# Shifting the next chunk's attention by one step in the first chunk of an mLSTM and two-block feed-forward kernel

## The diff under test

In the first chunk the attention of chunk 1 runs one step later: group k goes with step k + 1 of the first block, the last but one comes behind the first block's last output product, and the last group behind the first triple of the second block. The upkeep of the state (`keep`, `update_state`) moves with it, `c_hi` and `c_lo` go from triple 0 to triple 1, and `normalisers` from triple 1 to triple 2. Pieces 3 and 4 are loaded ahead of `stack_state`, piece 4 goes from GpSimd to VectorE and piece 9 from VectorE to GpSimd. In the opening the rows of the scores get a third buffer (in `hid`), and their transfers are issued one group earlier.

```diff
-        loads_beside = [[3], [4, 5], [], [6], [7], [8], [9], [10]]
+        loads_beside = [[3, 4], [], [5], [6], [7], [8], [9], [10]]
...
-        hi_beside1 = [[], [3], [4, 5], [], [6], [7], [8], [9, 10]]
+        hi_beside1 = [[3], [4], [5], [], [6], [7], [8], [9, 10]]
         hi_beside2 = [[11, 12], [13], [14, 15], [16], [], []]
-        lo_beside1 = [[], [3], [5], [], [6], [7], [8], [9]]
+        lo_beside1 = [[3], [4], [], [5], [6], [7], [8], []]
         lo_beside2 = [[11], [], [15], [], [], []]
-        pool_within = [4]
-        pool_behind = [10, 12, 13, 14, 16]
-        pool_pieces = pool_within + pool_behind
+        pool_behind = [9, 10, 12, 13, 14, 16]
+        pool_pieces = pool_behind
...
+        def first_rows(k):
+            return qk_s[:, k % 3] if k % 3 < 2 else hid
+        def opening(c):
+            return isinstance(c, int) and c == 0
+        def lag(c):
+            return 1 if opening(c) else 0
...
             for k in range(2, QUADS):
-                first_quad(k)
+                if k + 1 < QUADS:
+                    load_rows(k + 1)
+                load_keys(0, k)
...
                 if first:
+                    for n in loads_beside[0]:
+                        load_piece(n)
                     for k in range(2):
                         load_fading(c + 1, k)
                     load_decay(c + 1, 2)
-                    for n in loads_beside[0]:
-                        load_piece(n)
                     stack_state(c)
                     load_stack(c + 1, 2)
                     load_decay(c + 1, 3)
-                    for n in loads_beside[1]:
-                        load_piece(n)
...
# TensorE, body
-                        if more and not ahead:
-                            attend(c + 1, i - 1, True)
-                    elif more:
+                        if more and not ahead and i > lag(c):
+                            attend(c + 1, i - 1 - lag(c), True)
+                    if more and i == lag(c):
                         scores_ready(c + 1, 0)
                         for h in range(HQ):
                             score(c + 1, 0, h)
+                if opening(c):
+                    keep(c + 1, QUADS - 2)
                 block1_out(c, AB_TILES - 1)
-                if more:
+                if opening(c):
+                    attend(c + 1, QUADS - 2, True)
+                elif more:
                     if not final(c + 1):
                         keep(c + 1, QUADS - 1)
                     attend(c + 1, QUADS - 1, False)
                 for j in range(M_TILES):
                     hidden_triple(c, j)
+                    if opening(c) and j == 0:
+                        keep(c + 1, QUADS - 1)
+                        attend(c + 1, QUADS - 1, False)
                     if j >= 1:
                         block2_out(c, j - 1)
...
# ScalarE, body, behind the eight steps
+                if opening(c):
+                    q_hi(c + 1, QUADS - 1)
+                    k_hi(c + 1, QUADS - 1)
+                    quad_acts(c + 1, QUADS - 1)
...
-                    if more and j == 0 and not final(c + 1):
+                    if more and j == lag(c) and not final(c + 1):
                         c_hi(c + 1)
...
# VectorE, body, behind the eight steps
-                if more:
+                if opening(c):
+                    weigh(c + 1, QUADS - 2)
+                    evacuate(c + 1, QUADS - 3)
+                    q_lo(c + 1, QUADS - 1)
+                    k_lo(c + 1, QUADS - 1)
+                    update_state(c + 1, QUADS - 2)
+                elif more:
                     weigh(c + 1, QUADS - 1)
                     evacuate(c + 1, QUADS - 2)
...
                 for u in range(3):
                     x1_lo(u)
-                if more:
+                if opening(c):
+                    weigh(c + 1, QUADS - 1)
+                    evacuate(c + 1, QUADS - 2)
+                elif more:
                     if not final(c + 1):
                         update_state(c + 1, QUADS - 1)
                     evacuate(c + 1, QUADS - 1)
                 for j in range(M_TILES):
                     hidden_max(c, AB_TILES + j)
                     hidden_lo(c, AB_TILES + j)
+                    if opening(c) and j == 0:
+                        update_state(c + 1, QUADS - 1)
+                        evacuate(c + 1, QUADS - 1)
...
-                    if more and j == 1:
+                    if more and j == 1 + lag(c):
                         normalisers(c + 1)
```

More of the change, by code:

```diff
@@ L156, in build @@
         quad_in = [s["quad_in0"], s["quad_in1"]]
+        first_in = [sem(f"first_in{i}") for i in range(3)]
         rows_in = [s["rows_in0"], s["rows_in1"]]
@@ L340, in decay_loaded @@
             past = not isinstance(c, int) or c > 1 or k > 4
-            return once_loaded(c, k) - (16 * (2 - k % 2) if past else 0)
+            return once_loaded(c - 1, k) - (16 * (2 - k % 2) if past else 0)
+        def first_rows(k):
[4 more added lines that the diff above has]
+            return 1 if opening(c) else 0
         def once_loaded(c, k):
@@ L437, in load_decay, with load_rows @@
                 sp.dma_start(decay(c, k), phi_d[c, k].partition_broadcast(P)).then_inc(landed, 16)
[L439 to L447, removed]
+            def load_rows(k):
+                if k == 2:
+                    sp.wait_ge(s["warm_ok"], 2)
+                if k >= 2:
+                    sp.wait_ge(s["scored"], max(k - 2, 1))
+                sp.dma_start(first_rows(k)[0:DIM].rearrange("r a n -> r (a n)"), qkT[0, k, 0:DIM, :]).then_inc(first_in[k % 3], 16)
             def load_stack(c, k):
@@ L550, in _ @@
             sp.wait_ge(s["zero_ok"], 1)
-            load_rows(0, 0, DIM)
+            load_rows(0)
             load_keys(0, 0)
@@ L554, in _ @@
             load_w3(1)
-            first_quad(1)
+            load_rows(1)
+            load_keys(0, 1)
             load_values(0, 1)
@@ L560, in _ @@
             load_decay(0, 2)
+            load_rows(2)
             load_decay(0, 3)
             for k in range(2, QUADS):
-                first_quad(k)
+                if k + 1 < QUADS:
+                    load_rows(k + 1)
+                load_keys(0, k)
                 load_values(0, k)
@@ L732, in _ @@
                 set_ones(1, k)
-                if k == 3:
-                    for n in pool_within:
-                        piece_lo(pool, n)
             for n in pool_behind:
@@ L751, in mm, with model_product @@
                 return pe.matmul(o, l, r, start=start, stop=stop)
-            def model_product(dst, hi, lo, rem, cols, x, hi_ready=None, lo_ready=None, count=0):
+            def model_product(dst, hi, lo, rem, cols, x, hi_ready=None, lo_ready=None, count=0, rem_piece=None):
                 if hi_ready is None:
@@ L760, in model_product @@
                         mm(dst[:], hi[:, t, cols], x[:, t, 1, :], False, False)
+                    if rem_piece is not None:
+                        piece_done(pe, rem_piece)
                     mm(dst[:], rem[:, cols], x[:, 2, 0, :], False, False)
@@ L822, in first_scores @@
                 slot = k % 2
-                pe.wait_ge(quad_in[slot], once_loaded(0, k))
+                pe.wait_ge(first_in[k % 3], 16 * (k // 3 + 1))
+                if k % 3 == 2:
+                    pe.wait_ge(s["warm_ok"], 2)
                 wait(pe, s["weighted"], k)
@@ L826, in first_scores @@
                     hs = slice(h * L, (h + 1) * L)
-                    last = mm(sbank[:, hs], k_s[0:Z_ROWS, slot, hs], q_s[0:Z_ROWS, slot, hs], True, True)
+                    last = mm(sbank[:, hs], first_rows(k)[0:Z_ROWS, 0, hs], first_rows(k)[0:Z_ROWS, 1, hs], True, True)
                 last.then_inc(s["scored"], 1)
@@ L890, in hidden_pair @@
                     n = 2 * i + side
-                    if side == 1 and keeping and i > 1 and not (isinstance(c, int) and c == 0):
+                    if side == 1 and keeping and i > 1 and not opening(c):
                         keep(c + 1, i - 1)
@@ L897, in hidden_pair @@
                         ring_freed(pe, c, n - 2)
+                    late = n == AB_TILES and isinstance(c, int) and c == 0
                     model_product(ring[n % 2], ab_hi, ab_lo, ab_rem, ab_cols(side, i), xT,
-                                  *((s["x_hi"], s["x_ok"], 3 * c) if n == 0 else ())).then_inc(s["ring_full"], 1)
-                if keeping and (i == 1 or isinstance(c, int) and c == 0):
-                    keep(c + 1, i - 1)
+                                  *((None, None, 0, N_AB - 1) if late else ()), *((s["x_hi"], s["x_ok"], 3 * c) if n == 0 else ())).then_inc(s["ring_full"], 1)
+                if keeping and opening(c):
+                    if i >= 2:
+                        keep(c + 1, i - 2)
+                elif keeping and i == 1:
+                    keep(c + 1, 0)
             def block1_out(c, i):
@@ L1055, in body @@
                     if isinstance(c, int) and c == 0 and i == AB_TILES // 2:
```

(30 more changed lines are left out.)

## The program it belongs to

```python
for t in range(S):
    m_new = np.maximum(f_gate[:, :, t] + m, i_gate[:, :, t])
    f_stab = np.exp(f_gate[:, :, t] + m - m_new)
    i_stab = np.exp(i_gate[:, :, t] - m_new)
    C = f_stab[..., None, None] * C + i_stab[..., None, None] * np.einsum('bhd,bhe->bhde', vt, kt)
    n = f_stab[..., None] * n + i_stab[..., None] * kt
    y[:, :, t] = sigmoid(o_gate[:, :, t]) * (C @ qt) / np.maximum(np.abs(n . qt), 1.0)
x = (x @ w1) * (x @ w2) @ w3 @ w_out                       # d_ff 1024
out = np.maximum(np.maximum(x @ w1, x @ w2), x @ w3) @ w_out  # d_ff 768
```

## The kernel as it stood

| what | value |
|---|---|
| time, median of 3 | 675.71 us (673.66 to 676.66) |
| profiled execution: its own time / span | 674.67 us / 673.0 us |
| TensorE (PE) matmul busy | 658.3 us, 98% |
| VectorE busy | 419.1 us, 62% |
| ScalarE busy | 291.2 us, 43% |
| GpSimd busy | 126.9 us, 19% |
| DMA, mean rate | 121 GB/s |
| chain that ended last | PE 87%, DMA 6%, DVE 2% |

### Profiler output for the unedited kernel

The page is one execution under the profiler, slowest core; times in us unless marked ns, Lnnn a source line. Parts: engine busy times, 40 slices in busy tenths (PEclk is TensorE's granted clock), DMA queues, the critical chain, the costliest instruction groups (busy, mean ns, idle before and its releaser), DMA issues.

```text
span 673.0 us, 10869 instructions
## 1 busy us (share of the span) xinstructions
PE 658.3 (98%) x3427; PEld 545.2 (81%) x3427; DVE 419.1 (62%) x690; ACT 291.2 (43%) x585; POOL 126.9 (19%) x165
## 2 busy tenths in 40 slices
PE   8999799999999999999999999999999999999997
PEld 6798688778888888888888888888888888888785
DVE  7699488776677746677756578755667745422423
ACT  1777455632654432555432555432545422322211
POOL 4443243334123003132103032102032100000000
PEclk9999899999999999999999999999999999999999
DMA  7887766555466235455225345216355211100001
GB/s 226 275 268 204 187 166 173 148 165 162 132 151 151 59 106 149 119 141 148 72 92 163 119 128 151 85 68 176 91 142 143 83 64 38 39 1 0 1 1 39
DMA packets 54469, 81.21 MB, mean 121 GB/s; under 512 B 6154, under 2 KB 29898, under 8 KB 54434
## 3 DMA queue, kind: packets, MB, share of 16 engines
q1 hardware_dynamic: 53906, 80.06, 42.4%
q10 hardware_dynamic: 528, 0.70, 0.3%
HBM read 69.96 MB, written 7.55 MB: 115 GB/s over the span
## 4 chain that ended last, share of the span: by engine, by line
PE 87%; DMA 6%; DVE 2%; SPq 2%; issue 1%; ACT 1%; POOL 0%; DVEq 0%; ACTq 0%; POOLq 0%
PE ring L751 52%; PE acc L751 23%; PE ybank L751 6%; PE sbank L751 3%; PE tbank L751 2%; DMA c_st<-c_first 1%; DMA qk_s<-in_qkT 1%; DMA vn_s<-in_vn 1%; DMA stage<-in_wout 1%; DMA n_all<-n_d 1%; DMA w1o_raw<-in_wout 1%; SPq L536 1%; DVE mx_rem L395 0%; POOL decay_s L703 0%; ACT gm L1090 0%
## 5 line engine op out<-in xcount | busy, mean ns | idle before, releaser
L751 PE MATMUL ring<-x1T,mx_hi 128*128 128x512 f32 x432 | 151.5, 391 | 2.0 <-DVE hid L1469 1.3
L751 PE MATMUL ring<-xT,ab_hi 128*128 128x512 f32 x384 | 138.8, 402 | 0.1
L1090 ACT ACTIVATE gm<-hid 128x512 fp32r<-128x512 f32 x84 | 53.1, 632 | 178.9 <-DVE hid L1473 118.2
L1454 DVE TENSOR_TENSOR gm<-hid,gm 128x512 fp32r<-128x512 f32 x84 | 66.9, 796 | 59.1 <-ACT gm L1090 58.6
L751 PE MATMUL acc<-gm,wp 128*128 128x512 f32 x384 | 98.1, 398 | 0.4 <-DVE gm L1454 0.4
L751 PEld LDWEIGHTS ring<-x1T,mx_hi 128*128 128x128 f32 x432 | 81.0, 188 | 20.4 <-issue 2.2
L703 POOL TENSOR_TENSOR decay_s<-decay_s,causal 128x512 f32<-128x512 f32 x38 | 55.3, 1454 | 213.1 <-DMA decay_s<-phi_d 205.3
L1090 ACT ACTIVATE left<-ring 128x512 f32<-128x512 f32 x84 | 50.1, 597 | 90.6 <-PE ring L751 90.6
L751 PEld LDWEIGHTS acc<-gm,wp 128*128 128x128 f32 x384 | 70.9, 188 | 16.4 <-issue 0.5
L751 PEld LDWEIGHTS ring<-xT,ab_hi 128*128 128x128 f32 x384 | 72.4, 189 | 14.5 <-issue 0.2
L751 PE MATMUL ring<-x1T,mx_lo 128*128 128x512 f32 x216 | 84.1, 389 | 0.0
(11 more groups left out here) (180 smaller groups left out, 956.1 us busy)
## 6 DMA issues: line engine op xcount, KB each, us to landing
qk_s<-in_qkT SPq DMA_DIRECT2D x40, 480.0 KB, 7.2
decay_s<-phi_d SPq DMA_DIRECT2D x38, 256.0 KB, 3.7
vn_s<-in_vn SPq DMA_DIRECT2D x48, 84.0 KB, 4.5
w_raw<-in_w3T SPq DMA_DIRECT2D x7, 512.0 KB, 5.6
e_s<-e_d SPq DMA_DIRECT2D x40, 82.0 KB
y_d<-y_t SPq DMA_DIRECT2D x40, 80.0 KB
out_y<-stage SPq DMA_DIRECT2D x11, 256.0 KB, 2.2
xT<-r_d SPq DMA_DIRECT2D x35, 80.0 KB
```

What stands on the lines that cost most here:

```text
L751: return pe.matmul(o, l, r, start=start, stop=stop)
L1090: return act.activation(o, i, ACT.Copy)
L1454: dve.tensor_tensor(gm[:, i % 2, 1, :], hid[:, i % 2, :], f32(gm[:, i % 2, 0, :]), ALU.subtract).then_inc(s["gm_ok"], 1)
```

## Forecast, written ahead of the run

The prediction took TensorE to bound the kernel and summed -6.4 us removed, +2 for group 7's preparation, +4.7 for the piece chain and +3 for the later normalisers to +3.3 us: 679.0 us, range 670.0 to 684.0.

## Measured

Slower: a run takes 1.5% more time than it did.

The changed kernel takes 684.78 us (median of 4, 684.54 to 688.2) against 676.18 us before: ratio 1.0147, 95% interval 1.0105 to 1.0188. It is slower by 8.6 us; the time lies 0.8 us above the top of the forecast's range.

The account below looks back on a forecast made before the run.

Parts of the forecast that it names:

- the side: Whole kernel: slower, by 3.3 us; chances slower by over 0.5% 0.45, within 0.5% 0.25, faster by over 0.5% 0.30.
- The gain of 6.4 us, from the wait for the copied state and the lower clock behind it: First block: TensorE's 4.9 us wait for the copied state and 1.5 us of lower clock in the first attend are removed.
- The opening gives nothing.: Opening: no gain, as TensorE is busy there nearly throughout.
- What gives it back is the second block of this chunk.: Second block of the first chunk: the gain of 6.4 us is given back there, for a sum of +3.3 us.
- 2 us for the preparation of group 7 between the blocks: Behind the first block: ScalarE and VectorE must prepare group 7 before the block's result can be copied, costing 2 us.
- The chain from the evacuation of group 6 over piece 12 and group 7 to piece 13, 6 us of new wait, 4.7 us net: Second block: chain about 21 us, TensorE's work beside it about 14 us; some 6 us new wait, less 1.3 us.
- 3 us from the later normalisers: Second block: normalisers one triple later; 10.4 us to the gate product's last row stall VectorE, about 3 us reach TensorE.
- The way to the other side, all 6.4 us kept: Transfers land earlier, the piece chain hides in the two-tile ring, the whole 6.4 us stay, giving 669.5 us.

## Looking back

### Why the prediction was right on the side and too small on the size

The change takes 8.6 us more (684.78 against 676.18 us, ratio 1.0147, interval 1.0105 to 1.0188); the forecast was 3.3 us more, 679.0 us. The main cause is the lag, that is, moving the next chunk's attention, which is done group of heads by group of heads, one step later in the first block. With everything but the lag the kernel took 671.61 us, so the lag costs 13.2 us on top of the rest. Weight pieces (parts of the weights that are loaded, and split into a high and a low part, during the first chunk) are queued on SyncE behind transfers that wait for that attention. Against the steps of the first block their transfers therefore come later, while ScalarE, which takes its work in a fixed order, still asks for each piece in its old step and holds up the attention's next group meanwhile. Asking for two pieces later gave back 6.9 us (677.85 us), issuing two more ahead of the transfers that wait gave another 3.9 us (673.94 us), and the last 2.3 us to 671.61 us are in part the same again. Whether the lag costs as much with the old lists of pieces was not run.

The side came out right, but only in part for the reasons given. With the two pieces asked for later the kernel was 2.4 us slower than the one before (677.85 against 675.48 us), close to the forecast's 3.3 us; that closeness is in part luck, as the rest of the change gained 3.9 us which the forecast had put at nothing.

- **The gain of 6.4 us, from the wait for the copied state and the lower clock behind it.** Right as a mechanism: that wait, 4.9 us before, is not in the changed kernel. But a part of it was to be had without the lag: with the lag alone undone the wait was 2.0 us with no lower clock behind it.
- **"The opening gives nothing."** The opening itself did not get shorter (the first block began at 57.72 against 58.11 us). But the rest of the change was not worth nothing: with the lag alone undone the kernel took 671.61 against 675.48 us. The new lists alone gave 673.97 us, with an interval that touches no change; how the rest splits between lists and third row buffer stays open.
- **"What gives it back is the second block of this chunk."** This is the step that failed: the sum has no term for new waits of TensorE in and right behind the first block, and there they were 12.4 us. TensorE waited 3.9 us until 84.8 us and 0.9 and 7.6 us until 127.8 us. The two long waits were put down to an update of the state on VectorE, and both were really ScalarE standing in front of a piece (7.4 us for piece 5, 5.5 us for piece 10) that had been issued at 75.4 us and 117.3 us, behind group values whose tile an attend must free first. Against the kernel without the lag piece 5 landed 2.4 us later and was asked for 4.9 us earlier, as the attention's work, and TensorE's wait of 2.0 us for the copied state, no longer stood ahead of that place; piece 10 landed 5.9 us later and was asked for 1.0 us later. With piece 5 asked for one step later the kernel took 681.98 us, with piece 10 asked for in the second block 681.46 us, with both 677.85 us: 6.9 us. The forecast followed such a chain for pieces 12 and 13 and did not ask the same of pieces 5 and 10. The Trainium skill, "PSUM — Partial Sum Buffer", section "Engine vs sequencer instructions", says that the queues of ScalarE and VectorE are strict first-in, first-out. The Trainium skill, "DMA: Bandwidth & Descriptors", section "Anatomy of one DMA — SWDGE (gpsimd) path", says that a wait on a semaphore happens on the sequencer that issues the transfer, before it goes out, and that the DMA engines themselves do not wait; that section is on GpSimd's path, while SyncE issues the transfers here. This case's traces agree with both: group 7's row split, whose rows' transfer had been issued at 107.28 us, ran 0.75 us behind the start of piece 10's copy at 123.34 us; and SyncE issued nothing between 114.5 us and the group values at 116.86 us, with piece 10's transfer 0.4 us behind them.
- **2 us for the preparation of group 7 between the blocks.** The size was near once piece 10 was out of the way: with both pieces moved TensorE waited 1.0 us for the weights of group 6 and 0.9 us behind the split of group 7. In the change itself the place cost 8.5 us of waiting (0.9 + 7.6), and 2.1 us more at the lower clock: the attend behind it took 2.65 us where one at full clock takes about 1.4 us, and the first four matmuls of the first triple took 1.8 us where they take 0.9 us.
- **The chain from the evacuation of group 6 over piece 12 and group 7 to piece 13, 6 us of new wait, 4.7 us net.** Right as a mechanism and near in size where it could show: with pieces 5 and 10 asked for later TensorE waited 0.8 and 4.0 us there, and issuing pieces 12 and 13 ahead of the evacuations brought 3.9 us (673.94 against 677.85 us). In the change itself only 2.0 us of wait stood there. The likely reason is that the stalls ahead of it had made TensorE late already, so that waits in series hide one another and the terms of the sum could not simply be added; but the wait grew only in runs that also split piece 10 in the first triple, and no run separates the two.
- **3 us from the later normalisers.** The link is there, the term too large: TensorE waited 0.4 us before the sixth triple in the changed kernel, 1.7 us with pieces 12 and 13 also issued early, and 2.1 us at most, with piece 5 alone asked for later.
- **The way to the other side, all 6.4 us kept.** (The time before less 6.4 us is 669.3 us, not 669.5 us.) It needed the transfers to land earlier. Pieces 5 and 10 landed later than without the lag, and it did not come. With pieces 5 and 10 asked for later and pieces 12 and 13 issued earlier the kernel with the lag still took 673.94 us, 2.3 us above the one without it. A part of this rest is the same fault at piece 8: ScalarE waited 2.5 us for it, and TensorE 1.4 us behind that in step 7; what the lag would cost with every piece in time is not shown.

### What to carry to other kernels

When a piece of work is moved, follow every transfer that is issued behind it in the same queue, and compare the new issue with the place at which an in-order engine asks for the data. That engine may also get to its place sooner, as for piece 5 here, when the moved work no longer stands ahead of it. The work that stands behind that place pays too, though it needs nothing of the transfer. A wait that the profile puts down to a short VectorE operation is to be followed back through that operation's own idle time until a transfer or a long operation is found. And a change made of several parts is worth running with one part undone: here everything but the named idea gained 3.9 us, and the idea on top of it lost 13.2 us.

### What the runs showed of the hardware

TensorE's clock after waits of about 2 us was not the same each time. With only the lag undone TensorE waited 2.05 us from 69.2 us and went on at full clock: the granted clock was 1.00 in the stretch from 70 to 78 us. In the changed kernel it waited 2.02 us from 149.4 us, began again at full clock, and some 1.3 us later fell to the lower one, 1.2 GHz, for about 3.4 us (worked out from the granted clocks below). The changed kernel by stretches (the stretch, then its length and the busy time of TensorE, its weight loads, VectorE, ScalarE and GpSimd in us, each with its count, the granted clock, the DMA share and GB/s), and the output product at the lower and at the full clock:

```profile
150.00:152.00 2.00, 0.61 (x3) 0.53 (x4) 2.00 (x3) 2.00 (x5) 0.00 (x0) 1.00 0.59 150
152.00:154.00 2.00, 2.00 (x8) 1.58 (x7) 0.12 (x1) 0.81 (x2) 1.83 (x1) 0.69 0.52 184
154.00:156.00 2.00, 2.00 (x7) 1.51 (x6) 1.23 (x2) 0.63 (x1) 0.00 (x0) 0.50 0.36 134
156.00:158.00 2.00, 2.00 (x10) 1.66 (x9) 1.87 (x5) 0.00 (x0) 0.00 (x0) 0.96 0.32 116
```

```profile
153.84 3.08 PE L759 MATMUL acc<-gm,wo 128*128 128x512 f32 x8
...
162.21 2.02 PE L759 MATMUL acc<-gm,wo 128*128 128x512 f32 x8
```

So that 2 us wait cost over 1 us more behind it. With piece 5 alone asked for later, TensorE waited 2.08 us before 168.66 us and again kept the full clock (granted clock 1.00 from 168 to 174 us). The eight waits of 3.5 to 7.6 us, in six of the kernels, all had the lower clock behind them.
